# Order of work within a head pair, 128-row tail pieces and fused row scales in an attention and two-MLP kernel

### What is the reference?

```python
# B, H, S, D = 4, 8, 576, 64
scores = q @ k.T / sqrt(D); scores = where(causal, -1e9, scores)
a = exp(scores - scores.max(-1)); a /= a.sum(-1) + 1e-09
local = a @ v
q_p = phi(q)                         # phi(x) = (x if x > 0 else exp(x) - 1) + 1
mem_out = (q_p @ M_prev) / (q_p @ z_prev + 1e-6)
g = 1 / (1 + exp(-beta))             # one number per head
attn = g * mem_out + (1 - g) * local # then (B*S, H*D) = 2304 x 512
x = (silu(attn @ w_gate) * (attn @ w_val)) @ w_out   # d_ff 1536
h = x @ w_in;  out = (h * sigmoid(1.702 * h)) @ w_out2  # d_ff 2048
```

### Which lines change?

Four things change. First, pieces of 64 rows (the tail of q, k and phi, and the tail's own probabilities) become 128 rows, zero-filled by GpSimd at the start. Second, the row scale takes two VectorE operations in place of three: 1/((sum + 1e-9) * c), with c = 1/(1 - g) (or 1/g for phi, whose chain falls from four to three). Third, in TensorE's list transposes, 64-row scores and value matmuls stand in fewer, longer groups; units 7 and 8 lie in the same two banks as 5 and 6, in other columns, and the maxima of units 5 to 8 wait for all four. Fourth, the other engines' lists are reordered, and the groups of units whose rows are scaled together are now 0; 1, 2; 3, 4; 5 to 8.

```diff
 QTILES = 4
 UNITS = 2 * QTILES + 1
 UNIT_W = [576] + [P * (QTILES - u // 2) for u in range(2 * QTILES)]
-UNIT_AT = [sum(UNIT_W[:u]) for u in range(UNITS)]
+UNIT_AT = [0] + [5 * P + sum(UNIT_W[1:u]) for u in range(1, UNITS)]
+PROB_W = 5 * P + sum(UNIT_W[1:])
 UNIT_BANK = [2] + [2, 3] * QTILES
 
 UNIT_BANK_FIRST = [2, 0, 1, 6, 7, 2, 3, 0, 1]
-ROW_GROUPS = [(0, 3), (3, 5), (5, 7), (7, 9)]
+ROW_GROUPS = [(0, 1), (1, 3), (3, 5), (5, 9)]
 T_UNITS = 7
 T_BANK = [0, 1, 0, 1, 0, 1, 0]
 START = 2
...
         k_in = sb("k_in", [P, 2, 5, 2, D], stack=att)
         phi = sb("phi", [P, 2, 5, 2 * D], stack=att)
         phi_s = sb("phi_s", [P, 5, 2 * D], stack=att)
-        prob = [sb(f"prob{par}", [P, sum(UNIT_W)], stack=att) for par in range(2)]
+        prob = [sb(f"prob{par}", [P, PROB_W], stack=att) for par in range(2)]
 
         v_in = sb("v_in", [P, 2, 5, 2, D], stack=att)
         m_in = sb("m_in", [P, 2, P], stack=att)
...
         m_l = sb("m_l", [P, P], F32R, att)
         v_h = sb("v_h", [P, 5, 2, P], F32R, att)
         v_l = sb("v_l", [P, 5, 2, P], F32R, att)
-        norm = sb("norm", [P, 3, 10], stack=att)
+        norm = sb("norm", [P, 2, 10], stack=att)
         phi_r = sb("phi_r", [P, 10], stack=att)
         phiT_h = sb("phiT_h", [P, S], F32R, att)
         phiT_l = sb("phiT_l", [P, S], F32R, att)
         negmax = sb("negmax", [P, UNITS], stack=att)
-        rowsum = sb("rowsum", [P, 3, UNITS], stack=att)
+        rowsum = sb("rowsum", [P, 2, UNITS], stack=att)
         rowscale = sb("rowscale", [P, UNITS], stack=att)
         pT_h = sb("pT_h", [P, 2, HEAD_W], F32R, att)
         pT_l = sb("pT_l", [P, 2, HEAD_W], F32R, att)
...
                       ring[:, at:at + 2 * n].rearrange("p (h q) -> p h q", h=2))]
             if which == 6:
                 c = slice(QTILES * KT_W, HEAD_W)
-                found.append((pT_h[0:ST, :, c], pT_l[0:ST, :, c],
-                              ring[0:ST, at + 2 * n:at + 2 * n + P].rearrange(
+                found.append((pT_h[:, :, c], pT_l[:, :, c],
+                              ring[:, at + 2 * n:at + 2 * n + P].rearrange(
                                   "p (h q) -> p h q", h=2)))
             return found
 
         def unit_bank(m, u):
             return (UNIT_BANK_FIRST if isinstance(m, int) and m == 0 else UNIT_BANK)[u]
+
+        def unit_col(m, u):
+
+            return 2 * P if u >= 7 and not (isinstance(m, int) and m == 0) else 0
 
         def unit_banks(m, u):
             at = unit_bank(m, u)
...
             def transposes(src, par, dst=tr):
 
                 for t in range(5):
-                    rows = P if t < 4 else ST
-                    tile = src[0:rows, par, t] if par is not None else src[0:rows, t]
+                    tile = src[:, par, t] if par is not None else src[:, t]
                     if par is not None:
                         tile = tile.rearrange("p h d -> p (h d)")
-                    last = nc.tensor.transpose(dst[:, t * P:t * P + rows], tile,
-                                               ident[0:rows, 0:rows])
+                    last = nc.tensor.transpose(dst[:, t * P:(t + 1) * P], tile, ident[:])
                 return last
 
             def tr_q(m, par):
...
                 dst = []
                 for h in range(2):
                     u = unit(i, h)
-                    at = unit_bank(m, u) * BANK
-                    before = [b for b in range(u) if unit_bank(m, u) in unit_banks(m, b)]
+                    at = unit_bank(m, u) * BANK + unit_col(m, u)
+                    before = [b for b in range(u) if unit_bank(m, u) in unit_banks(m, b)
+                              and unit_col(m, u) == 0]
                     if before:
                         pe.wait_ge(maxed, m * UNITS + before[-1] + 1)
                     dst.append(psum[:, at:at + w])
...
                 else:
                     pe.wait_ge(p_split, START + m * T_UNITS - which)
                 for n, (u, j) in enumerate(blocks):
-                    rows = ST if j == 4 else P
                     at = T_BANK[which] * BANK + n * P
-                    src = prob[par][:, UNIT_AT[u] + j * P:UNIT_AT[u] + j * P + rows]
-                    last = nc.tensor.transpose(ring[0:rows, at:at + P], src, ident[:])
+                    src = prob[par][:, UNIT_AT[u] + j * P:UNIT_AT[u] + (j + 1) * P]
+                    last = nc.tensor.transpose(ring[:, at:at + P], src, ident[:])
                 last.then_inc(p_tr, 1)
 
             halves = ((0, 256), (256, S))
...
 
             def value_part(m, h, j):
 
-                rows = P if j < 4 else ST
                 needs = {0: 1 + h, 1: 3 + h, 2: 5, 3: 6, 4: 6}[j]
                 pe.wait_ge(p_split, START + m * T_UNITS + needs + 1)
                 if h == 0 and j == 0:
...
                     if a >= b:
                         continue
                     at = j * KT_W + (a if j < 4 else 0)
-                    last = three(o_acc[:, a:b], v_h[0:rows, j, h, :], v_l[0:rows, j, h, :],
-                                 pT_h[0:rows, h, at:at + b - a], pT_l[0:rows, h, at:at + b - a],
+                    last = three(o_acc[:, a:b], v_h[:, j, h, :], v_l[:, j, h, :],
+                                 pT_h[:, h, at:at + b - a], pT_l[:, h, at:at + b - a],
                                  False, h == 1 and ((b == 256 and j == 1) or j == 4))
                 if h == 1 and j == 4:
                     last.then_inc(o_done, 1)
...
                 last_scores(m, par)
                 prob_transposes(n, old, 1)
                 prob_transposes(n, old, 2)
+                if not final:
+                    tr_q(m + 1, old)
                 memory_part(n)
                 tile_scores(m, par, 3)
-                if not final:
-                    tr_q(m + 1, old)
-                value_part(n, 0, 0)
                 prob_transposes(n, old, 3)
                 prob_transposes(n, old, 4)
+                value_part(n, 0, 0)
+                value_part(n, 1, 0)
                 tile_scores(m, par, 2)
-                value_part(n, 1, 0)
                 if not final:
                     tr_k(m + 1, old)
                 prob_transposes(n, old, 5)
+                prob_transposes(n, old, 6)
+                value_part(n, 0, 1)
                 tile_scores(m, par, 1)
-                value_part(n, 0, 1)
-                prob_transposes(n, old, 6)
                 tile_scores(m, par, 0)
                 value_part(n, 1, 1)
                 value_part(n, 0, 2)
                 value_part(n, 1, 2)
-                tr_phi(m)
                 value_part(n, 0, 3)
                 value_part(n, 1, 3)
+                tr_phi(m)
                 prob_transposes(m, par, 0)
                 value_part(n, 0, 4)
                 value_part(n, 1, 4)
...
             nc.vector.tensor_scalar(omg[:], g_tmp[:, 2], -1.0, 1.0, ALU.mult, ALU.add
                                     ).then_inc(g_step, 1)
             dve.wait_ge(g_step, 4)
+            nc.vector.reciprocal(g_tmp[:, 0], omg[:]).then_inc(g_step, 1)
             omg_b = omg_unit[:].rearrange("p (b f) u -> p b f u", f=FT)
             nc.vector.tensor_copy(g_pair[:].rearrange("p (b f) h -> p b (f h)", f=FT),
-                                  g_tmp[:, 2].unsqueeze(1).to_broadcast([P, B, H]))
-            omg_v = omg[:].rearrange("p (f h) -> p f h", h=2)
+                                  g_tmp[:, 1].unsqueeze(1).to_broadcast([P, B, H]))
+            dve.wait_ge(g_step, 5)
+            omg_v = g_tmp[:, 0].rearrange("p (f h) -> p f h", h=2)
             for i in range(QTILES):
                 nc.vector.tensor_copy(omg_b[:, :, :, 1 + 2 * i:3 + 2 * i],
                                       omg_v.unsqueeze(1).to_broadcast([P, B, FT, 2]))
...
                     nc.vector.tensor_reduce(norm[:, 0], phi_s[:].rearrange(
                         "p t (h d) -> p (t h) d", h=2), AX_X, ALU.add).then_inc(norm_step, 1)
                 elif step == 1:
-                    dve.wait_ge(norm_step, 3 * m + 1)
-                    nc.vector.tensor_scalar(norm[:, 1], norm[:, 0], 1e-6, None, ALU.add
-                                            ).then_inc(norm_step, 1)
-                elif step == 2:
-                    dve.wait_ge(norm_step, 3 * m + 2)
-                    nc.vector.reciprocal(norm[:, 2], norm[:, 1]).then_inc(norm_step, 1)
+                    dve.wait_ge(norm_step, 2 * m + 1)
+                    nc.vector.scalar_tensor_tensor(
+                        out=norm[:, 1].rearrange("p (t h) -> p t h", h=2),
+                        in0=norm[:, 0].rearrange("p (t h) -> p t h", h=2), scalar=1e-6,
+                        in1=g_pair[:, bass.ds(m, 1), :].to_broadcast([P, 5, 2]),
+                        op0=ALU.add, op1=ALU.mult).then_inc(norm_step, 1)
                 else:
-                    dve.wait_ge(norm_step, 3 * m + 3)
-                    nc.vector.tensor_tensor(
-                        phi_r[:].rearrange("p (t h) -> p t h", h=2),
```

(80 more changed lines are left out.)

### What does the profiler show before the change?

The page is one execution under the profiler, slowest core; times in us unless marked ns, Lnnn a source line. Parts: engine busy times, 40 slices in busy tenths (PEclk is TensorE's granted clock), DMA queues, the critical chain, the costliest instruction groups (busy, mean ns, idle before and its releaser), DMA issues.

```text
span 1152.1 us, 18040 instructions
## 1 busy us (share of the span) xinstructions
PE 1109.2 (96%) x5872; PEld 927.4 (80%) x5872; DVE 648.2 (56%) x1317; ACT 496.9 (43%) x912; POOL 575.7 (50%) x381
## 2 busy tenths in 40 slices
PE   5999999999799999999999998999989999999987
PEld 3888888887688888888888888988878888888876
DVE  6999999996464246236325635453354344333355
ACT  4777877786322232223233333333333243233343
POOL 4666656666344444444343437644344444444464
PEclk8999999999899999999999999999999999999999
DMA  5222222233323233333323234432232342242252
GB/s 121 66 52 49 59 64 54 48 92 84 109 85 108 83 109 95 96 99 92 106 85 110 83 110 138 128 110 92 91 127 91 99 138 91 93 144 92 92 171 67
DMA packets 188677, 110.11 MB, mean 96 GB/s; under 512 B 65888, under 2 KB 168288, under 8 KB 188512
## 3 DMA queue, kind: packets, MB, share of 16 engines
q1 hardware_dynamic: 186528, 105.42, 31.4%
q10 hardware_dynamic: 2112, 4.19, 1.0%
HBM read 104.86 MB, written 4.72 MB: 95 GB/s over the span
## 4 chain that ended last, share of the span: by engine, by line
PE 84%; ACT 5%; issue 4%; DVE 4%; SPq 1%; ACTq 0%; DVEq 0%; DMA 0%; POOL 0%; POOLq 0%
PE psum L424 27%; PE psum L425 26%; PE psum L426 26%; ACT prob L977 3%; PE psum L399 2%; PE psum L487 2%; PE psum L459 2%; DVE hid_l L893 1%; DVE hid_h L890 1%; ACT pT_h L953 1%; ACT qlast_h L939 1%; DVE prob L769 0%; ACT y L1079 0%; SPq L311 0%; DVE pT_l L760 0%
## 5 line engine op out<-in xcount | busy, mean ns | idle before, releaser
L1219 POOL TENSOR_TENSOR w_s<-w_stage,w_s 128x1024 fp32r<-128x1024 f32 (+1 forms) x140 | 403.6, 2884 | 460.3 <-ACT w_s L1037 460.3
L1037 ACT CAST w_s<-w_stage 128x1024 fp32r<-128x1024 f32 (+1 forms) x140 | 172.8, 1235 | 271.9 <-PE psum L426 267.1
L424 PE MATMUL psum<-xs,w_s 128*128 (+1 forms) x640 | 249.3, 389 | 0.3 <-issue 0.3
L425 PE MATMUL psum<-xs,w_s 128*128 (+1 forms) x640 | 249.1, 389 | 0.0
L426 PE MATMUL psum<-xs,w_s 128*128 (+1 forms) x640 | 249.1, 389 | 0.0
L1059 ACT ACTIVATE sig<-psum 128x512 f32<-128x512 f32 (+1 forms) x140 | 77.7, 555 | 281.4 <-PE psum L426 281.4
L886 DVE TENSOR_TENSOR hid<-psum,sig 128x512 f32<-128x512 f32 (+1 forms) x80 | 50.8, 635 | 192.8 <-ACT sig L1059 192.8
L880 DVE TENSOR_TENSOR gated<-psum,sig 128x512 f32<-128x512 f32 (+1 forms) x60 | 38.2, 637 | 206.1 <-ACT sig L1059 206.1
L424 PEld LDWEIGHTS psum<-xs,w_s 128*128 128x128 f32 x640 | 120.2, 188 | 25.3 <-issue 0.5
L426 PEld LDWEIGHTS psum<-xs,w_s 128*128 128x128 f32 x640 | 120.2, 188 | 25.1
L425 PEld LDWEIGHTS psum<-xs,w_s 128*128 128x128 f32 x640 | 120.1, 188 | 24.7
(11 more groups left out here) (110 smaller groups left out, 1869.5 us busy)
## 6 DMA issues: line engine op xcount, KB each, us to landing
w_stage<-in_moe_w_out_dram SPq DMA_DIRECT2D x140, 256.0 KB, 3.0
w_stage<-in_moe_w_in_dram SPq DMA_DIRECT2D x80, 256.0 KB, 2.7
w_stage<-in_moe_w_gate_dram SPq DMA_DIRECT2D x60, 256.0 KB, 3.0
w_stage<-in_moe_w_val_dram SPq DMA_DIRECT2D x60, 256.0 KB, 3.4
q_in<-in_q_dram SPq DMA_DIRECT2D x32, 128.0 KB, 2.4
k_in<-in_k_dram SPq DMA_DIRECT2D x32, 128.0 KB, 2.5
v_in<-in_v_dram SPq DMA_DIRECT2D x32, 128.0 KB, 2.4
out_dram<-y ACTq DMA_DIRECT2D x4, 1024.0 KB, 4.3
```

Source lines behind the costliest of these rows:

```text
L424: nc.tensor.matmul(dst, ah, bh, start=start, stop=False, skip_group_check=True)
L425: nc.tensor.matmul(dst, ah, bl, start=False, stop=False, skip_group_check=True)
L1037: nc.scalar.copy(w_h[:, slot, a:b], w_stage[slot][:, a:b]).then_inc(w_hi, 1)
L1219: nc.gpsimd.tensor_tensor(w_l[:, slot, a:b], w_stage[slot][:, a:b], w_h[:, slot, a:b], ALU.subtract).then_inc(w_split, 1)
```

### How long did it take before?

| what | us |
|---|---|
| three runs, median (lowest to highest) | 1155.43 (1155.02 to 1155.82) |
| span of the profiled execution | 1152.1 |
| busy in it: TensorE, VectorE, ScalarE, GpSimd | 1109.2, 648.2, 496.9, 575.7 |
| busy in 100 to 200 us, within the attention: TensorE, its weight loads, VectorE, ScalarE, GpSimd | 98.49, 81.50, 91.71, 78.86, 64.32 |
| one head pair in the loop: start of GpSimd's scaling of phi at 99.85 and again at 116.26 | 16.4 |
| TensorE's idle before score matmuls (L459) until row maxima were taken, in 100 to 200 us | 4.5, in 12 waits |

### What did the forecast say?

The prediction took a ring of waits through VectorE, ScalarE and GpSimd to bound each head pair: 10.3 us plus 6.6 and 3.1, 19.7 to 20.0, some 3.3 over 16.4; for 15 pairs 49 us, so 1203 us, between 1180 and 1222.

### Faster or slower?

Slower: a run takes 6.0% more time than it did.

The changed kernel took 1224.40 us (1218.35 to 1229.63), the kernel before 1155.61 us. The ratio is 1.0595, with a 95% interval of 1.0572 to 1.0617: slower by 68.8 us.

What follows compares the result with a forecast made beforehand.

Steps and rivals of the forecast that it cites:

- a ring over ScalarE, VectorE and GpSimd: Attention head pair: late last row scale closes a wait loop of 19.7 to 20.0 us, some 3.3 us over 16.4.
- the sum of the ring: Head pair: 10.3 us from the maximum of unit 5, plus VectorE's 6.6 and 3.1 us, giving 19.7 to 20.0 us.
- from the sums of phi to the next unit 5: VectorE's list in a head pair: 6.6 us before, plus five more low parts, 3.1 us.
- The other half of the ring: From unit 5's maximum through exps, clip, phi, scales and GpSimd's scaling and phi times z: 10.3 us.
- TensorE's new grouping: Attention: if GpSimd and phi hide, fewer TensorE switches save 0.8 to 1.0 us a pair, 1142 us; chance of faster 0.10.
- the fused scales: VectorE in attention: five small operations fewer a head pair, near 0.1 us each.

### Why was the prediction wrong?

The forecast was a slower kernel, 1203 us with a range of 1180 to 1222, and 1224.4 was measured. The side and the mechanism held; the size was too small, 47 us against 69. Of the 21 us between them, 16 lie in the 15 head pairs (4.4 us more for each, and not 3.3) and 5 outside them.

**What held.** The forecast said that releasing the row scales of units 5 to 8 behind the clip, the making of phi and the low part of phi closes a ring over ScalarE, VectorE and GpSimd, that is a chain of waits that comes back to its start one pair later. The changed kernel shows it: TensorE stands idle for 3.4 us a pair before the transposes that need those rows, and the chain that ended last runs through the exp of the queries, the clip, the scale and GpSimd without touching TensorE. The main cause of the lost time is this ring: it made a head pair 20.7 us long instead of 16.3, which is 65 of the 69 us. Moving the two scale operations ahead of the clip took the changed kernel from 1224.4 to 1193.6 us, and releasing the scales late in the kernel before, with nothing else of the change, took that from 1156.3 to 1184.9 us. Most of the rest hangs on the lists of VectorE and ScalarE too: with scales, casts, exps and two maxima in other places and the last scale group split, but TensorE's new order and the 128-row pieces kept, the kernel took 1162.8 us, so that 62 of the 69 us were gone.

**What failed: the sum of the ring.** The step was "from the sums of phi to the next unit 5, VectorE took 6.6 us and now carries five more low parts, 3.1 us": 9.7 us, as if no wait were added to the list. It took 11.55 us in the trace (116.93 to 128.48). VectorE's waits for ScalarE in it are 0.72 us before the low parts of groups 3 and 4, 0.76 us before that of k, and 0.28 and 0.18 us before row scales, 1.94 us in all, where the 6.6 us of the kernel before held only 0.48 us of waits. The casts that VectorE waits for (the high parts) stand in ScalarE's list behind the exps of units 1 and 3, and these wait for row maxima, that of unit 1 for 2.69 us, which VectorE's new list takes later. The remaining 0.4 us of the miss were not taken apart. The other half of the ring was put too high, 10.3 against 9.15 us, mostly since GpSimd's four scalings were given the 2.42 us of the kernel before and took 1.63 us; in their new place VectorE no longer clips and makes phi beside them. The two errors partly cancel, which is luck. The forecast's terms add up to 20.0 us, and it went on with 19.7; the pair became 20.7 us.

**A cost that hides behind another.** Taking those casts ahead of the exps took only 0.46 us off a pair (1222.0 us), since after TensorE's idle time its clock was at the lower level, and its matmuls reached the same point just as late. Keeping TensorE busy with 30 throw-away transposes in that time took nothing off by itself (1227.8 us). Both together took 1.18 us off (1208.6 us), all of it from VectorE's half of the ring, 11.55 to 10.34 us. The pair of 19.5 us is close to the forecast's 19.7, but only since the other half, 9.16 us, stayed below the forecast's 10.3. So the missing microsecond is shown: two chains side by side, either of which alone holds the pair. The remedy for either looks worthless until the other is gone.

**The gains.** The forecast gave TensorE's new grouping 0.8 to 1.0 us a pair if nothing else were in the way, and the fused scales 0.1 us for each operation saved. The 128-row pieces and fused scales, without the new orders, gave 1152.4 against 1155.5 us and took 0.62 us off a pair, which agrees with the second; how much of it is the scales' is not shown, since the two were not run apart. They have no part in the loss. The first never arrived in a time. With VectorE's and ScalarE's old lists, TensorE's new order, with the new columns of units 7 and 8, took 1229.8 us, since it wants low parts before those lists make them. With lists made for it, and units 5 to 8 scaled in two groups, it took 1162.8 us, a pair of 16.4 us, what it had been before. Whether still better lists would let it pay stays open.

**Outside the pairs.** The forecast had nothing there. The trace has 2.3 us gained ahead of the first pair's scaling of phi and 7.4 us lost behind the last one's, 2.7 of them before the first MLP matmul, where the last pair's transposes wait 2.66 us for GpSimd once more. The other 4.7 us lie behind that matmul, where the change touches nothing, and were not traced to a cause. They may be no effect of the change: that stretch took 873.2 us in the changed kernel and 868.7 us in a kernel that differs from it only in having phi's norm behind two low parts.

### What carries over to other kernels?

When an operation is moved later in one engine's list, follow what it releases all the way round to the same operation in the next turn, and put into the sum not only the durations but each place where the list waits for another engine: here those waits were 1.9 of 11.6 us. An order for TensorE is only as good as the lists of the engines that feed it; change one and the others with it, or the mixture costs more than the order saves (6.4% here). If two costs that run side by side (here VectorE's waits for ScalarE and TensorE's lower clock) each look harmless when taken away alone, take them away together before ruling them out. And compare the length of the stretch that was changed as well as the whole time, which can move by some us elsewhere.

### What did the runs show of the hardware?

**GpSimd's scaling depends on what VectorE does.** In the kernel before, two of the 128x128 scalings began at about 107.9 and 108.4, while VectorE clipped and made phi (107.57 to 109.13, inputs in SBUF). In the changed kernel the four scalings of units 5 to 8 ran beside VectorE operations that read PSUM, or beside none. Minimum, median and maximum in ns, first of those two in the kernel before, then of all four in the changed one:

```profile
L1190 POOL TENSOR_SCALAR prob<-prob,rowscale x2: 601/766/930, 107.9 to 108.4; 128x128 f32<-128x128 f32 x2
```

```profile
L1187 POOL TENSOR_SCALAR prob<-prob,rowscale x4: 373/428/481, 113.3 to 114.6; 128x256 f32<-128x256 f32 x2, 128x128 f32<-128x128 f32 x2
```

The same 128x128 scaling took up to 930 ns in one place and 373 ns in the other. The kernel before has the comparison within itself: in its last pair, behind which no queries are clipped, the four scalings took 1.63 us and not 2.42, the 128x128 ones 373 ns on average.

```profile
270.04 1.63 POOL L1190 TENSOR_SCALAR prob<-prob,rowscale 128x256 f32<-128x256 f32 x4 [0.52 <-DVE rowscale L788]
```

And with the scale moved ahead of the clip in the changed kernel, they ran beside clip and phi again (104.17 to 105.85) and took up to 932 ns. The Trainium skill, in SBUF — State Buffer, section "Who interferes with whom", says that VectorE and GpSimd share a pair of SBUF ports as an exclusive lock, which a VectorE instruction takes when it has two SBUF inputs or runs in a two-port mode. By that rule the scalings beside clip and phi are the slow ones; the traces agree with it, 601 and 930 against 373 ns. No run here was made to single it out.

**TensorE's clock after an idle time.** Behind 3.4 us of idle time the granted clock dropped: eight transposes took 1.96 us where they took 1.09 us, and the first 512-wide scores 0.78 us where they took 0.50 us; those are the two levels of 1.2 and 2.4 GHz. The Trainium skill, in TensorE: Matmul & The Clock Gate, section "What's actually happening", says that the clock is halved by default and that activity brings it to full; the trace agrees. With the idle time filled by transposes alone, the granted clock of the changed kernel was 1.00 from 100 to 200 us, where it had been 0.89, and the eight transposes took 1.09 us again.

**A pause before the first MLP matmul that comes or stays away.** The 0.62 us a pair of the 128-row pieces and fused scales became only 3 us in the time. In that kernel's trace 3.2 us went into a pause: TensorE stood for 3.57 us before its first MLP matmul, and then ran it at the lower clock, where the kernel before paused for 0.33 us:

```profile
275.92 0.77 PE L427 MATMUL psum<-xs,w_s 128*128 128x512 f32 x1 [3.57 <-issue]
```

The stretch behind that matmul was 3.4 us longer too, for which no cause was found. In the fifteen traces of the study the pause is 0.33 or 0.34 us seven times and 3.56 or 3.57 us eight times, and nothing between. Two kernels that differ only in the thirty throw-away transposes have different ones, and not always the same way round: the changed kernel 0.33 us, and 3.57 with them; the one with ScalarE's list altered 3.56 us, and 0.33 with them. So 3 us of the difference between two times can be this pause, the 3.4 us by which the filled kernel is slower than the changed one (1227.8 against 1224.4) among them. Each kernel has one trace, so it is not known whether the pause goes with the kernel or with the run. The profile names no releaser for it, and its cause was not tried.
